# Gates of the second batch behind the experts, transposes ahead of the MLP, expert 0's low parts on VectorE

### What does this kernel compute?

```python
# attention: x = softmax(mask(q k^T / 8)) v, as rows of 512 for 1536 tokens
xn, en = x / (norm(x) + 1e-6), emb / (norm(emb) + 1e-6)
logits = xn @ en.T / tau
expert_idx = argmax(logits, axis=1)
gate_w = softmax(logits)[arange(N), expert_idx]
for e in range(8):                       # w1[e] 512x1024, w2[e] 1024x512
    mask = expert_idx == e
    out[mask] = gate_w[mask, None] * (maximum(x[mask] @ w1[e], 0) @ w2[e])
h = out @ w_in                           # 512x2048
y = maximum(0.01 * h, h) @ w_out         # 2048x512
```

### What was edited?

ScalarE's six gate exponentials of the second batch, and VectorE's part of that work, stand behind the expert loop; ScalarE waits at the old place for the sums of squares alone (`ss_done`). TensorE makes 64 transposes of a constant into an unused bank between the experts and the MLP. The low parts of expert 0's weights are made by VectorE two units after the high part, in even units, where GpSimd made them; the chunks are spread anew over the pairs (2, 2, 2, 3, 3, 3, 1 for pairs 1 to 7). In the expert loop ScalarE splits two more chunks before it copies a block's result, and TensorE waits for the last piece of w2 only where it uses it.

```diff
         def chunks_before(n):
-            return 2 * (n - 1) + (n > 5)
+            return 2 * (n - 1) + min(max(n - 4, 0), 3)
+        def has_chunk(n, i):
+            return n > 0 and (i == 2 or (i == 4 and n < 7) or (i == 0 and n in (4, 5, 6)))
...
@@ gpsimd, banded path
-                        if n > 0:
-                            weight_low_0(chunks_before(n) + r)
-                    if n in (5, 7):
-                        weight_low_0(chunks_before(n) + 2)
...
@@ scalar
-                if n > 0 and (i in (2, 4) or (i == 0 and n in (5, 7))):
-                    weight_high_0(chunks_before(n) + i // 2 - (n not in (5, 7)))
+                if has_chunk(n, i):
+                    weight_high_0(chunks_before(n) + i // 2 - (n not in (4, 5, 6)))
...
-            gate_exp(1)
+            act.wait_ge(ss_done, 2)
             with act.Fori(0, E, 2) as e0:
...
-                        next_weights(range(6, 12))
+                        next_weights(range(6, 14))
                         act.wait_ge(y_done, k + 1 + AHEAD)
                         act.wait_ge(y_stored, k * 16 + DMA_AHEAD)
                         act.activation(y_sb[:, :], y_ps[:, :], ACT.Copy).then_inc(yev_done, 1)
-                        next_weights(range(12, 16))
+                        next_weights(range(14, 16))
+            gate_exp(1)
...
@@ tensor
+            def keep_busy(records, ps):
+                for _ in range(records):
+                    pe.transpose(ps[:, 0:P], ident[:, :], ident[:, :])
...
-                        for piece in (2, 3):
-                            pe.wait_ge(split_done[piece], e * 4 + AHEAD)
                         for f in range(CF):
+                            if f % 4 == 0:
+                                pe.wait_ge(split_done[2 + f // 4], e * 4 + AHEAD)
...
+            keep_busy(64, bank[6])
             total = pe.value_load(itab[0:1, 2 * E:2 * E + 1], min_val=E, max_val=MAXB)
...
@@ vector
+            def weight_low_0(j):
+                dve.wait_ge(w0hi_done, j + 1)
+                at = slice(j * WCH, (j + 1) * WCH)
+                dve.tensor_tensor(loA[:, at], raw[:, at], hiA[:, at].bitcast(F32), ALU.subtract).then_inc(w0lo_done, 1)
...
+                    n, i = (u - 2) // QT, (u - 2) % QT
+                    if has_chunk(n, i):
+                        weight_low_0(chunks_before(n) + i // 2 - (n not in (4, 5, 6)))
                     if u % 2 == 1 and u > 2:
                         group_out((u - 3) // 2)
...
             square_sums()
-            inverse_norms(1)
-            gates(1)
             with dve.Fori(0, E, 2) as e0:
...
+            inverse_norms(1)
+            gates(1)
             total = dve.value_load(itab[0:1, 2 * E:2 * E + 1], min_val=E, max_val=MAXB)
```

More of the change, by code:

```diff
@@ L457, in sinks_together @@
                                  p_sb[:, g % 2, :, P:KW]).then_inc(ps_done, 1)
[L459 to L464, removed]
             def banded_path():
@@ L481, in general_path @@
                     ones_of(n)
-                for j in range(NCH // 2):
-                    weight_low_0(j)
                 norms(0)
@@ L486, in general_path @@
                     ones_of(n)
-                for j in range(NCH // 2, NCH):
-                    weight_low_0(j)
             pool.dma_start(y_tokens[N:N + P, :], zeros[:, :]).then_inc(y_stored, DMA_AHEAD)
@@ L1477, in general_path @@
                             first_batch(step)
+                    for j in range(b * NCH // B, (b + 1) * NCH // B):
+                        weight_low_0(j)
                 second_batch(lambda: None)
```

### Where does the old version spend its time?

One profiled execution on the slowest core, in us unless ns is written; L12 is line 12 of the kernel. 1 busy time (PEld: TensorE's weight loads), 2 busy tenths in 40 slices (PEclk: granted clock), 3 DMA queues, 4 the chain that ended last, 5 costly groups with the idle time before them and its releaser, 6 DMA issues.

```text
span 667.9 us, 10585 instructions
## 1 busy us (share of the span) xinstructions
PE 613.3 (92%) x3094; PEld 492.1 (74%) x3095; DVE 305.7 (46%) x842; ACT 287.2 (43%) x591; POOL 94.2 (14%) x201
## 2 busy tenths in 40 slices
PE   1999978993789999998999959999999999999997
PEld 1877756763578888777887747888878888788886
DVE  3566677675474145638427534333342222422222
ACT  1566656760574255748436533333332222422222
POOL 4011121220222222323222200000000000000000
PEclk9999999995799999999999969999999999999999
DMA  6166555532286117549618372000030000100001
GB/s 249 57 221 213 197 182 204 176 98 91 83 286 229 47 53 277 193 141 329 248 47 281 111 250 82 0 1 0 1 126 0 0 0 0 63 0 0 0 0 63
DMA packets 38114, 76.78 MB, mean 115 GB/s; under 512 B 2936, under 2 KB 15224, under 8 KB 37568
## 3 DMA queue, kind: packets, MB, share of 16 engines
q1 hardware_dynamic: 34992, 66.32, 28.7%
q0 software_dynamic: 2800, 9.18, 4.0%
q10 hardware_dynamic: 288, 0.88, 0.4%
HBM read 65.36 MB, written 11.01 MB: 114 GB/s over the span
## 4 chain that ended last, share of the span: by engine, by line
PE 51%; issue 25%; POOLq 8%; DVE 6%; DMA 5%; POOL 1%; DVEq 1%; ACT 1%; SPq 1%; ACTq 0%
PE bank L964 13%; PE bank L965 13%; PE bank L966 13%; PE bank L773 3%; DMA v_flat<-in_v 3%; PE bank L786 2%; POOLq L526 2%; PE bank L754 2%; PE bank L814 2%; PE bank L813 2%; POOLq L514 2%; DMA tau_f<-in_tau 1%; POOLq L517 1%; DVE p_sb L1154 1%; POOLq L523 1%
## 5 line engine op out<-in xcount | busy, mean ns | idle before, releaser
L1550 DVE TENSOR_TENSOR g_sb<-g_sb,bank 128x512 f32<-128x512 f32 x48 | 33.0, 687 | 139.9 <-ACT g_sb L718 139.9
L718 ACT ACTIVATE g_sb<-bank 128x512 f32<-128x512 f32 x48 | 28.7, 598 | 145.9 <-PE bank L966 145.8
L964 PE MATMUL bank<-yT_hi,hiA 128*128 128x512 f32 x192 | 76.1, 396 | 0.0
L964 PE MATMUL bank<-hiB,gT_hi 128*128 128x512 f32 x192 | 75.3, 392 | 0.5 <-DVE gT_lo L1552 0.2
L965 PE MATMUL bank<-yT_lo,hiA 128*128 128x512 f32 x192 | 75.2, 392 | 0.0
L966 PE MATMUL bank<-yT_hi,loA 128*128 128x512 f32 x192 | 75.2, 392 | 0.0
L966 PE MATMUL bank<-hiB,gT_lo 128*128 128x512 f32 x192 | 74.8, 389 | 0.0
L965 PE MATMUL bank<-loB,gT_hi 128*128 128x512 f32 x192 | 74.7, 389 | 0.0
L1488 DVE TENSOR_TENSOR loB<-raw,hiB 128x512 fp32r<-128x512 f32 x80 | 51.1, 685 | 27.9 <-ACT hiB L648 27.9
L1488 DVE TENSOR_TENSOR loA<-raw,hiA 128x512 fp32r<-128x512 f32 x64 | 40.0, 684 | 22.5 <-ACT hiA L648 22.5
L1154 DVE CUSTOM_DVE_ANT_0 p_sb<-bank,mask 128x288 f32<-128x288 f32 (+1 forms) x96 | 37.5, 427 | 27.5 <-PE bank L773 24.0
(11 more groups left out here) (209 smaller groups left out, 1191.2 us busy)
## 6 DMA issues: line engine op xcount, KB each, us to landing
raw<-in_w SPq DMA_DIRECT2D x32, 1024.0 KB, 5.9
v_flat<-in_v SPq DMA_DIRECT2D x8, 584.0 KB, 8.1
raw<-in_w_in SPq DMA_DIRECT2D x4, 1024.0 KB, 5.5
raw<-in_w_out SPq DMA_DIRECT2D x4, 1024.0 KB, 8.7
vT_sb<-in_vT SPq DMA_DIRECT2D x8, 448.0 KB, 6.7
k_sb<-in_kT SPq DMA_DIRECT2D x7, 480.0 KB, 4.2
x_tokens<-xc SPq DMA_DIRECT2D x24, 128.0 KB, 2.4
y_in<-y_tokens SPq DMA_DIRECT2D x12, 256.0 KB, 4.5
```

Of the source, the lines that this page charges most:

```text
L964: pe.matmul(ps, lhs_hi, rhs_hi, start=first_, stop=False)
L1550: dve.tensor_tensor(g_sb[f % 2][:, :], g_sb[f % 2][:, :], g_ps[f % 2][:, :], ALU.max).then_inc(leaky_done, 1)
```

### What were the times without the change?

| what | before |
|---|---|
| median time (3 runs) | 665.16 us (664.86 to 665.38) |
| profiled execution: own time, span | 669.64 us, 667.9 us |
| TensorE, VectorE, ScalarE, GpSimd busy | 613.3, 305.7, 287.2, 94.2 us |
| mean granted TensorE clock (1.00 is 2.4 GHz) | 0.972 |
| attention; experts; MLP (first to last TensorE work, from the trace) | to about 149 us; 165 to 384 us; 391 to 668 us |

### What did the forecast say?

TensorE was taken as the bound from the experts on, through its idle time and clock; in the attention no single engine, but a ring of waits. 665.2 - 5.5 - 2.5 + 1 - 0.5 = 657.7 us, range 653.5 to 661.5.

### What happened to the run time?

The kernel now needs 1.3% less time.

The changed kernel takes 656.68 us (median of 4 runs, 655.47 to 658.34) where the kernel before took 665.27 us beside it; the ratio is 0.9874, with a 95% interval of 0.9851 to 0.9896. That is 8.6 us less, forecast were 7.5.

What follows compares the result with a forecast made beforehand.

Steps and rivals of the forecast that it cites:

- The start of the experts: First block of the experts: gates moved off the path end TensorE's wait and the slow clock behind it; 5.5 us gained.
- the 3.75 us wait of TensorE for `h_sb`: Start of the experts: TensorE stands 3.75 us while ScalarE makes six gate exponentials; the change takes that chain off the path.
- the half clock behind it: Experts' start, after TensorE's stall: clock 0.58 in the next 4 us, costing about 2 us more; an unbroken stream keeps it up.
- The order of the weight splits: Expert loop: the later weight waits give perhaps 0.5 us.
- The transposes ahead of the MLP: Gap before the MLP: 64 transposes fill at most 7.8 us, hardly delay it and hold the clock; 2.5 us gained.
- The attention: Attention: VectorE gets 16 subtractions, partly offset by what GpSimd's low parts cost it; 1 us lost.
- the prediction's 10 us: Attention: VectorE's 16 subtractions of about 0.63 us each, 10 us in all.
- The way to the other side: VectorE's 10 us mostly on the attention's ring, transposes overrun, clock falls anyway: about 668 us; slower overall was given 0.05.

### Why was the prediction right, and which of its sums were not?

The total was right: 657.7 us forecast, 656.68 measured. Its terms were less so, and their errors cancelled: two gains were put too high (by 1.1 and 1.2 us), one far too low (by 1.9), and a loss of 1 us was not found. That the total came out within 1.0 us is in part luck.

**The main cause** of the gain is the move of the second batch's gates from the start of the experts to their end. Alone it took the time from 665.85 to 661.11 us, ratio 0.9934 (0.9917 to 0.9951), the largest of the four parts. In the changed kernel, putting it back lengthens the stretch from the first expert product to the last block's result from 207.9 to 213.0 us. When it is the last part added, the timed gain is smaller, about 2 us, with an error of about 2.5. The mechanism is a chain on ScalarE and VectorE. `h_sb`, the first half of the hidden layer behind its ReLU, comes 2.99 us sooner with the gates moved; VectorE enters its loop sooner too; and the first product that reads `hT`, the transpose of `h_sb`, starts 10.43 us after the first product instead of 14.61.

**The start of the experts, forecast 5.5 us, measured 4.4 alone** (3.3 to 5.5 by the interval, so the forecast lies at its edge). The prediction took the 3.75 us wait of TensorE for `h_sb` and added about 2 us for the half clock behind it. The place was right, the make-up of the sum was not. The wait did not vanish with the gates alone: 1.46 us of it stayed, because ScalarE still waits for the sums of squares there, which are done at 169.59 us, and begins its loop 1.79 us behind them, at 171.38 (1.79 us in the changed kernel too). What counts is the chain through `h_sb` and `hT_lo`, the low part of `hT` that VectorE makes: 4.2 us, of which 1.2 are VectorE's own share of the gates, which the prediction had not seen.

The slow clock costs time behind the first `hT` product of this block, not ahead of it. With the gates left in place and 32 transposes of a constant put into TensorE's wait, the clock was 1.00 right behind the wait, and yet the `hT` product started at the same 14.61 us: the slow products ahead of it had been hidden behind the wait for `hT_lo`. The time was unchanged (1.0002, 0.9984 to 1.0021), but in that run the clock fell once more behind the wait for `hT_lo`, so it does not price the fall. The traces do: from the first `hT` product to the first `y_sb`, the block's result, took 6.41 us in both kernels with the gates moved, and 6.41, 6.41, 6.99, 7.22, 7.98 and 8.08 us in the six with the gates at their old place. In this stretch the low clock thus cost 0 to 1.7 us in one execution, 0.8 on the average of these six, where the prediction had put 2.

**The order of the weight splits, forecast 0.5 us, measured 2.4 us alone** (0.9964, 0.9944 to 0.9983). This was the term sized too small by far. An expert with a single block leaves its last weight chunks no room: with four chunks behind `y_sb`, TensorE waited 2.04 us for `hT_lo` in the next block, with two 0.49 us. Two experts have one block, and each of the two blocks behind them became 1.1 to 1.5 us shorter in the traces. Whether the later wait of TensorE for the last piece of w2 has a share in it was not tried.

**The transposes ahead of the MLP, forecast 2.5 us, measured 1.3 us alone** (0.9981, 0.9966 to 0.9995). Their price was right: 64 took 7.15 us (7.8 at most had been forecast), and they delayed nothing, since `y_in`, the MLP's input, landed 0.76 to 1.57 us after their end in the three kernels that have them, and with them alone added it landed as long after the last `y_sb` as before (7.63 us). What was off is that the clock does not hold in every execution. It held at 1.00 in two of these kernels, and the way from the first transposes of `y_in` to the end was 274.2 and 274.3 us, some 2 us less than the 276.2 to 276.4 in four of the five kernels without them (277.3 in the fifth). In the third it fell to 0.67 in a five-microsecond stretch of the MLP's start, and the way was 275.8 us.

**The attention, forecast 1 us lost, no difference measured** (0.9996, 0.9980 to 1.0013, so between 0.9 us lost and 1.3 gained). VectorE's 16 subtractions took 11.0 us, 0.69 each; the prediction's 10 us came from a merged row, four in 2.50 us, in which they overlap. VectorE's busy time rose by 7.4 us only, so other operations of VectorE became shorter. One of them: a tiny operation on 128x48 integers took 1.07 us before, beside a low part of GpSimd, and 0.19 after. The Trainium skill, on the page "SBUF — State Buffer", section "Who interferes with whom", says that such a VectorE operation can need a pair of ports that VectorE and GpSimd hold in turn, and that the second to come is then fully blocked. These two numbers agree with it. Not every GpSimd operation blocks it, though: in the changed kernel a GpSimd power of 128x6 ran from 96.06 to 97.43 us, and the tiny operation at 96.28 still took 0.19 us. Whether the subtractions fitted into idle time or their cost was given back by such operations was not told apart.

The four ratios multiply to 0.9875, and the whole change measured 0.9874. The way to the other side that the prediction named, about 668 us, needed most of VectorE's 10 us on the attention's critical path and transposes that overrun; the low parts alone cost at most 0.9 us, and the transposes ended before `y_in` landed.

### What carries over to other kernels?

When an engine stands waiting at the start of a loop, look at what its supplier does just before the loop and ask who reads that: here six exponentials that only the last stage reads held up three engines. Price such a move by the first point at which the engines meet again (here 14.61 us after the first product, then 10.43), and count the slow clock only behind that point. A filled wait is not a shortened one: 32 transposes put into it left the time where it was. Where a stage prepares the next one's data in pieces, look at the shortest turn of the loop, because there the tail of one preparation meets the head of the next.

### What was not expected of the hardware?

The granted clock at one place differs between executions of kernels that are identical up to there. From the first product that reads `hT` to the first `y_sb`, the same work took 8.08 us in the kernel before and 6.41 in the kernel that has only the transposes ahead of the MLP added, and both had the gates at the same place. And filling one wait did not keep the clock up for long: behind 32 transposes it was 1.00, then TensorE stood 1.84 us waiting for `hT_lo`, and between 180 and 184 us, some 6 us after the transposes, the clock was 0.71.
